# Expert weights loaded in order of use by SyncE and split plainly; the last network's weights split ahead of the first tile

**Profiler page.** The page is one execution under the profiler, slowest core; times in us unless marked ns, Lnnn a source line. Parts: engine busy times, 40 slices in busy tenths (PEclk is TensorE's granted clock), DMA queues, the critical chain, the costliest instruction groups (busy, mean ns, idle before and its releaser), DMA issues.

```text
span 1053.5 us, 21421 instructions
## 1 busy us (share of the span) xinstructions
PE 901.1 (86%) x9314; PEld 801.8 (76%) x9314; DVE 573.0 (54%) x744; ACT 499.0 (47%) x636; POOL 99.2 (9%) x103
## 2 busy tenths in 40 slices
PE   0579899999989999998287778886999999999998
PEld 0258888878878888887287777775788888888887
DVE  2588697857889778841646676551231313232221
ACT  3778767766786767521255654440221212122211
POOL 2000000000000000000215444431000000000000
PEclk9678788867886978875578988888899999999999
DMA  6131312440441341101774444402101010100000
GB/s 135 30 77 32 77 52 57 106 107 2 107 107 50 60 106 47 34 16 54 284 262 146 150 172 155 167 28 81 34 1 60 1 60 8 53 10 21 16 16 31
DMA packets 145573, 79.29 MB, mean 75 GB/s; under 512 B 127875, under 2 KB 140956, under 8 KB 143426
## 3 DMA queue, kind: packets, MB, share of 16 engines
q1 hardware_dynamic: 141122, 47.23, 17.9%
q0 software_dynamic: 4352, 30.63, 8.1%
HBM read 61.36 MB, written 17.32 MB: 75 GB/s over the span
## 4 chain that ended last, share of the span: by engine, by line
PE 77%; issue 7%; ACT 7%; DVE 6%; SPq 2%; DMA 1%; POOL 0%; POOLq 0%; DVEq 0%; ACTq 0%
PE bank L598 7%; PE scores L582 7%; PE sums_bank L582 7%; PE bank L582 7%; PE bank L392 6%; PE scores L505 5%; PE bank L338 5%; PE bank L391 4%; PE sums_bank L505 3%; PE bank L406 3%; ACT expert_w_high L813 3%; PE bank L429 3%; PE sums_bank L319 2%; PE bank L521 2%; DVE expert_w_low L1243 2%
## 5 line engine op out<-in xcount | busy, mean ns | idle before, releaser
L1024 DVE TENSOR_TENSOR arena<-arena 96x512 f32<-96x512 f32 (+1 forms) x96 | 98.4, 1083 | 7.2 <-ACT arena L715 3.4
L894 ACT ACTIVATE ffn_h_high<-arena 128x512 fp32r<-128x512 f32 x36 | 22.8, 632 | 154.3 <-DVE arena L1328 154.3
L392 PE MATMUL bank<-arena 128*128 128x48 f32 x384 | 92.8, 346 | 0.2 <-issue 0.2
L715 ACT ACTIVATE arena<-bank 96x512 f32<-96x512 f32 x96 | 54.0, 587 | 70.2 <-PE bank L338 69.9
L392 PEld LDWEIGHTS bank<-arena 128*128 128x128 f32 x384 | 79.7, 266 | 0.0
L391 PE MATMUL bank<-arena 96*128 96x48 f32 x320 | 78.5, 335 | 0.9 <-ACT arena L731 0.9
L338 PE MATMUL bank<-ident,arena 128*96 128x128 f32 x384 | 69.6, 334 | 9.4 <-DVE arena L989 8.7
L1243 DVE TENSOR_TENSOR expert_w_low<-arena,expert_w_high 128x1024 fp32r<-128x1024 f32 x24 | 48.3, 2068 | 40.8 <-ACT expert_w_high L813 40.0
L338 PEld LDWEIGHTS bank<-ident,arena 128*96 128x96 f32 x384 | 56.3, 166 | 18.2 <-DVE arena L989 10.3
L365 PE MATMUL scores<-arena 96*32 96x32 f32 x1536 | 59.2, 205 | 11.7 <-issue 8.0
L391 PEld LDWEIGHTS bank<-arena 96*128 96x128 f32 x320 | 66.9, 258 | 1.3 <-issue 1.2
(11 more groups left out here) (210 smaller groups left out, 2507.3 us busy)
## 6 DMA issues: line engine op xcount, KB each, us to landing
x_rows<-arena SPq DMA_DIRECT2D x24, 192.5 KB, 3.1
arena<-in_a_re SPq DMA_DIRECT2D x24, 192.0 KB, 3.9
arena<-in_a_im SPq DMA_DIRECT2D x24, 192.0 KB, 3.8
arena<-in_q SPq DMA_DIRECT2D x24, 192.0 KB, 3.6
arena<-in_k SPq DMA_DIRECT2D x24, 192.0 KB, 3.7
arena<-in_v SPq DMA_DIRECT2D x24, 192.0 KB, 3.7
x<-arena SPq DMA_DIRECT2D x24, 192.0 KB, 3.0
arena<-x SPq DMA_DIRECT2D x6, 768.0 KB, 5.2
```

The lines of the kernel that those rows point to most:

```text
L392: ins = pe.matmul(y, a_mats[:, hh, :], v_tok[n % 2][:, hh, :], start=(c == 0), stop=True)
L1024: return vec.tensor_tensor(dst, src, factors[m % 2][0:2 * D, :, col:col + count].unsqueeze(3).to_broadcast([2 * D, HH, count, 16]), ALU.mult)
```

**Old kernel.**

| what | value |
|---|---|
| time before, median of 3 (lowest to highest) | 1047.77 us (1045.17 to 1051.66) |
| profiled execution, own time / its span | 1055.48 us / 1053.5 us |
| TensorE matmuls busy | 901.1 us, 86% of the span |
| VectorE busy / ScalarE busy | 573.0 us, 54% / 499.0 us, 47% |
| `L813`, ScalarE, high part of a third of expert_w1 (24 of 128x1024) | 51.6 us, mean 2222 ns |
| `L820`, ScalarE, high part of expert_w2 (8 of 128x3072) | 22.1 us, mean 2764 ns |
| `L1425`, GpSimd, gather of 128 tokens (16) | 40.5 us, mean 2534 ns |
| granted TensorE clock, 480 to 520 us / 560 to 580 us / 760 us to the end | 0.50 / 0.95 / 0.99 |

**Reference program.**

```python
# attention, per step t: decays a = a_re + i*a_im, magnitude bounded by 0.999
S_re, S_im = a * S + k[t] (outer) v[t]      # 4 batches x 8 heads, 768 steps, 48 x 48 states
y[t] = q[t] @ S_re
# network of experts on x (3072, 384); 8 experts of 384 -> 1024 -> 384
do_compute = x @ w_skip > 0                 # the other tokens pass unchanged
e_idx = argmax(x @ w_gate); gate_w = its softmax share
out = x; out[do_compute] += gate_w * (relu(x @ w1[e_idx]) @ w2[e_idx])
# last network
h = np.maximum(np.maximum(x @ w1, x @ w2), x @ w3)   # 384 -> 768
return h @ w_out
```

**Modification.** The weights of an expert tile are now loaded by SyncE with plain DMAs, three for `w1` and one for `w2`, at an address read from a register. `w1` is laid out so that both engines split it in contiguous columns, its high part has two buffers, its low part is made in place, and VectorE may split each third once ScalarE has rounded it. The last network's weights are loaded in the last steps of the attention, and both engines split them before the first tile; before, they were loaded after the first two tiles' gathers were asked for, and one of the four was split in each of the first four tiles. `v_tok` moves in the arena so that those loads find free room.

```diff
-        q_tok, k_tok, v_tok = ([arena.take([HH, D]) for i in range(2)] for x in range(3))
+        q_tok, k_tok = ([arena.take([HH, D]) for i in range(2)] for x in range(2))
...
+        v_tok = [arena.take([HH, D]) for i in range(2)]
...
-        ew1_low = arena.rounded("expert_w1_low", [KC * F_], at=0)[:, :]
-        w_row = arena.take([NT], U32)
+        over_lists = arena.rounded("expert_w1_high1", [KC * F_], at=0)[:, :]
+        tile_expert = arena.take([NT], I32, parts=1)
...
-        ew1 = [arena.take([KC * F_]) for i in range(2)]
+        ew1, ew1_low = zip(*(arena.split_in_place(f"expert_w1_low{i}", KC * F_) for i in range(2)))
         ew2, ew2_low = zip(*(arena.split_in_place(f"expert_w2_low{i}", FJ * DM) for i in range(2)))
-        ew1_high = arena.rounded("expert_w1_high", [KC * F_])[:, :]
+        ew1_high = [arena.rounded("expert_w1_high0", [KC * F_])[:, :], over_lists]
...
-                    xv = ex_x[i][a][:, 0:DM].rearrange("p (m c) -> p c m", c=KC)
-                    ins = pe.transpose(et_bank[n // 4][:, n % 4 * P:n % 4 * P + P], xv[:, c, :], ident[:, :])
+                    ins = pe.transpose(et_bank[n // 4][:, n % 4 * P:n % 4 * P + P], ex_x[i][a][:, c * P:(c + 1) * P], ident[:, :])
...
-                w = [x.rearrange("p (c j m) -> p c j m", c=KC, j=FJ) for x in (ew1_high, ew1_low)]
+                w = [x.rearrange("p (c j m) -> p c j m", c=KC, j=FJ) for x in (ew1_high[i], ew1_low[i])]
...
-                act.wait_ge(ex_w1_in[t % 2], 16 * (t // 2 + 1))
-                if t > 0:
-                    act.wait_ge(up_done, 4 * t)
+                act.wait_ge(ex_w1_in[t % 2], 16 * KC * (t // 2 + 1))
+                if t > 1:
+                    act.wait_ge(up_done, 4 * (t - 1))
                 for c in range(KC):
-                    ins = act.activation(by_unit(ew1_high)[:, c], by_column(ew1[t % 2])[:, c], ACT.Copy)
-                ins.then_inc(w1_high_ready, 1)
+                    cols = slice(c * F_, (c + 1) * F_)
+                    act.activation(ew1_high[t % 2][:, cols], ew1[t % 2][:, cols], ACT.Copy).then_inc(w1_high_ready, 1)
...
             act.wait_ge(gated, 2 * N)
+            for i in range(4):
+                split_ffn_weights(i)
             with act.If(used > 0):
...
-                split_ffn_weights(t)
...
-            vec.tensor_scalar(te_sum[:, :], te_sum[:, :], float(E - 1), float(P), ALU.min, ALU.mult).then_inc(list_step, 1)
-            vec.wait_ge(list_step, 20)
-            vec.tensor_scalar(te_sum[:, :], te_sum[:, :], part_f[:, 0:1], None, ALU.add).then_inc(list_step, 1)
+            vec.tensor_scalar(tile_expert[:, :], te_sum[0:1, :], float(E - 1), None, ALU.min).then_inc(list_step, 1)
             vec.tensor_copy(tiles_used[:, :], ends[0:1, E - 1:E]).then_inc(list_step, 1)
-            vec.wait_ge(list_step, 21)
-            vec.tensor_copy(w_row[:, :], te_sum[:, :]).then_inc(list_step, 1)
...
             def split_w1(t):
-                vec.wait_ge(w1_high_ready, t + 1)
+                i = t % 2
                 for c in range(KC):
-                    ins = vec.tensor_tensor(by_unit(ew1_low)[:, c], by_column(ew1[t % 2])[:, c], by_unit(ew1_high)[:, c].bitcast(F32),
-                                            ALU.subtract)
+                    cols = slice(c * F_, (c + 1) * F_)
+                    vec.wait_ge(w1_high_ready, KC * t + c + 1)
+                    ins = vec.tensor_tensor(ew1_low[i][:, cols], ew1[i][:, cols], ew1_high[i][:, cols].bitcast(F32), ALU.subtract)
                 ins.then_inc(w1_low_ready, 1)
...
+            for i in range(4):
+                split_ffn_weights(i)
             vec.wait_ge(list_step, TILES_COUNTED)
             used = vec.value_load(tiles_used[:, :], min_val=0, max_val=NT)
...
-                split_ffn_weights(t)
...
-            def gather_w1(t):
-                if t > 1:
-                    pool.wait_ge(w1_low_ready, t - 1)
-                pool.indirect_dma_start(out=ew1[t % 2], out_offset=None, in_=w1_rows,
-                                        in_offset=off(ap=w_row[:, t:t + 1], axis=0)).then_inc(ex_w1_in[t % 2], 16)
-
-            def gather_w2(t):
-                if t > 1:
-                    pool.wait_ge(down_done, 2 * (t - 1))
-                pool.indirect_dma_start(out=ew2[t % 2], out_offset=None, in_=w2_rows,
-                                        in_offset=off(ap=w_row[:, t:t + 1], axis=0)).then_inc(ex_w2_in[t % 2], 16)
...
-            pool.memset(past[:, 3:4], 0.0).then_inc(x_asked, 1)
 
             def expert_tile(t):
                 with pool.If(used > t + 2):
-                    gather_w1(t + 2)
-                    gather_w2(t + 2)
                     gather_x(t + 2)
...
+            def load_ffn_weights(i):
+                if i < 3:
+                    sync.dma_start(fw[i].rearrange("p (c f) -> p c f", c=KC), (w1, w2, w3)[i].rearrange("(c p) f -> p c f", p=P)).then_inc(
+                        f_w_in, 16)
+                else:
+                    sync.dma_start(fw[3].rearrange("p (j d) -> p j d", j=FJ2), w_out.rearrange("(j p) d -> p j d", p=P)).then_inc(f_w_in, 16)
+
+            def load_all_ffn_weights():
+                sync.wait_ge(k_scaled, N)
+                sync.wait_ge(q_scaled, N)
+                sync.wait_ge(key_end_step, key_ends_before(N))
+                sync.wait_ge(cosine_ready, N)
+                sync.wait_ge(spans_summed, N)
+                for i in range(4):
+                    load_ffn_weights(i)
...
             for i in range(N + 3):
+                if i == N:
+                    load_all_ffn_weights()
                 if i - 3 in STEPS:
...
-            sync.wait_ge(x_asked, 1)
-            for dst, src in zip(fw, (w1, w2, w3)):
-                sync.dma_start(dst.rearrange("p (c f) -> p c f", c=KC), src.rearrange("(c p) f -> p c f", p=P)).then_inc(f_w_in, 16)
-            sync.dma_start(fw[3].rearrange("p (j d) -> p j d", j=FJ2), w_out.rearrange("(j p) d -> p j d", p=P)).then_inc(f_w_in, 16)
+            def load_w1(t):
+                if t > 1:
+                    sync.wait_ge(up_done, 4 * (t - 1))
+                expert = sync.value_load(tile_expert[:, t:t + 1], min_val=0, max_val=E - 1)
+                for c in range(KC):
+                    sync.dma_start(ew1[t % 2][:, c * F_:(c + 1) * F_], moe_w1[bass.ds(expert, 1), c * P:(c + 1) * P, :].rearrange(
+                        "e p f -> p (e f)")).then_inc(ex_w1_in[t % 2], 16)
+                return expert
+
+            def load_w2(t, expert):
+                if t > 1:
+                    sync.wait_ge(down_done, 2 * (t - 1))
+                sync.dma_start(ew2[t % 2].rearrange("p (j d) -> p j d", j=FJ), moe_w2[bass.ds(expert, 1), :, :].rearrange(
+                    "e (j p) d -> p (e j) d", p=P)).then_inc(ex_w2_in[t % 2], 16)
+
+            def load_tile(t):
+                expert = load_w1(t)
+                load_w2(t, expert)
+
+            def nested_tile(t):
+                with sync.If(used > t + 2):
+                    load_tile(t + 2)
+                    if t + 3 < NT:
+                        nested_tile(t + 1)
+
+            sync.wait_ge(gated, 2 * N)
+            sync.wait_ge(exp_done, N)
+            sync.wait_ge(list_step, TILES_COUNTED)
+            used = sync.value_load(tiles_used[:, :], min_val=0, max_val=NT)
+            for t in range(2):
+                with sync.If(used > t):
+                    load_tile(t)
+            nested_tile(0)
```

More of the change, by code:

```diff
@@ L198, in build @@
         ex_z = [[arena.take([DM]) for a in range(EA)] for i in range(2)]
-        w1_rows = moe_w1.rearrange("e (p c) f -> (e p) (c f)", c=KC)
-        w2_rows = moe_w2.rearrange("e (p j) d -> (e p) (j d)", j=FJ)
         off = bass.IndirectOffsetOnAxis
@@ L251, in build @@
         up_done, h_high, h_low, down_done, z_done = (sem(f"expert_{x}") for x in ("up_done", "h_high", "h_low", "down_done", "z_done"))
-        x_asked, f_w_in, f_w_high, f_w_low = sem("x_asked"), sem("ffn_w_in"), sem("ffn_w_high"), sem("ffn_w_low")
+        f_w_in, f_w_high, f_w_low = sem("ffn_w_in"), sem("ffn_w_high"), sem("ffn_w_low")
         f_x_in, f_out = ([sem(f"ffn_{x}{i}") for i in range(2)] for x in ("x_in", "out"))
@@ L256, in build @@
         f_up_done, f_taken = ([sem(f"ffn_{x}{i}") for i in range(3)] for x in ("up_done", "taken"))
-        HOT, TILES_COUNTED, SLOTS, IN_ROW, WHO_READY = 4, 23, 30, 37, 38
+        HOT, TILES_COUNTED, SLOTS, IN_ROW, WHO_READY = 4, 21, 28, 35, 36
         def flat(t):
@@ L272, in heads @@
             return slice(bl * H, (bl + 1) * H)
[L274 to L278, removed]
         STEPS = range(N)
@@ L1197, in _ @@
             vec.wait_ge(list_step, 19)
-            vec.tensor_scalar(te_sum[:, :], te_sum[:, :], float(E - 1), float(P), ALU.min, ALU.mult).then_inc(list_step, 1)
-            vec.wait_ge(list_step, 20)
-            vec.tensor_scalar(te_sum[:, :], te_sum[:, :], part_f[:, 0:1], None, ALU.add).then_inc(list_step, 1)
```

(21 more changed lines are left out.)

**Effect.** Change in run time: -4.4%.

The changed kernel takes 1001.17 us (median of 4 runs, 997.29 to 1006.61) against 1047.76 us (median of 4) of the kernel before. The ratio is 0.956, 95% interval 0.949 to 0.962, so the change gives 46.6 us by the medians. The forecast of 1024 us (1009 to 1039) had the direction and not the size. Ratios here leave disturbed executions out, so they are not quotients of the medians: beside the first four experiments the kernel before has a median of 1052.8 us over seven executions, and 1044.5 us over the four of them that were undisturbed.

A forecast was written before the change was run, and what follows sets the result against it. The prediction took TensorE's wait for the split of the next w1 to bound the experts' stage. Seven periods give back 31 us, the later first tile costs 6, token gathers 2: 1048 - 25 + 2 = 1025; predicted 1024 us, likely 1009 to 1039.

The forecast's parts named there:

- Main cause: Experts' stage: TensorE waits between tiles for the next w1's split; plain columns end it some 6.5 us after the up product.
- The lengths of the pieces: Split of w1: a plain piece should take about 1.1 us on VectorE and about 1.0 on ScalarE.
- The step that failed: the period: Experts' loop: a tile goes from 24.9 to 20.5 us; seven periods give back 7 x 4.4 = 31 us.
- the stretch between up products: Experts' loop: down product, 1.5 us of transposes and 0.5 us of waiting remain, about 10.5 us.
- The later first tile: Before the first tile: VectorE splits the last network's weights first, so the up product starts near 538, 6 us later.
- slack: Later expert tiles: they gain nothing from losing the last network's splits, which cost no time there.
- The gathers of tokens: Experts' stage: 2 us left for token gathers that now come last.
- The feared other side: Plain loads crowd token gathers, period stays near 25 us, attention's stores delayed 6 us: about 1060 us; slower by over 1%: 0.05.
- The sum: Whole kernel: -25 us, plus 2 us for token gathers, 1048 - 25 + 2 = 1025.

The follow-up runs named there:

- the first four experiments: Kernel before with plain columns alone 1008.34 us; changed kernel with a wait for w2's split 1068.34; experts' part alone 1008.37; last network's part alone on kernel before 1052.63.

**Why the prediction was right in direction and too small.**

The forecast was 1024 us, likely 1009 to 1039, some 24 us faster; by the medians the kernel became 46.6 us faster, to 1001.17.

- **Main cause, right.** The forecast had TensorE wait between tiles for the split of the next w1, and short pieces in plain columns close that wait. So it was: TensorE waited before each of seven up products, 4.7 us a time, while ScalarE and then VectorE read w1 in every eighth column, and plain columns by themselves are enough to close the wait. With nothing but them put into the kernel before, the pieces went from 2222 to 1048 ns on ScalarE and from 2068 to 1221 ns on VectorE, the period (from one tile's up product to the next tile's) from 24.86 to 19.18 us (18.44 with the whole change), and the time to 1008.3 us, 0.966 of the kernel before (0.957 to 0.975). Whether a signal for each piece with the strided columns left would have closed the wait as well was not tried.
- **The lengths of the pieces, right.** The forecast had 1.0 us for a plain piece on ScalarE (measured 1.05) and 1.1 on VectorE (1.22). The Trainium skill, page "Vector Engine (DVE) Microarchitecture Reference", section "Measured stream behaviour on trn2", has an operation on VectorE at 1.73 ns a column with one source hopping 4 KiB at every element, against 1.054 with all contiguous, and says that small steps cost more than large ones; here one source steps by eight elements, and 2068 / 1024 = 2.02 ns stand against 1220 / 1024 = 1.19, each with the fixed part of an instruction in it, so the measurements agree in direction and rough size.
- **The step that failed: the period, "with an up product of about 10 us the period is 20.5".** The period measured 18.44 us, so seven of them gave back 44.9 us and not 31. The term that was mis-sized is the up product: the forecast closed the wait and kept the slow up product that the wait was making. An up product took 10.1 to 11.6 us before because its first half ran at the lower clock after each idle wait (granted clock 0.72 over one of them, 582.5 to 588.4 us, and 1.00 right after). With the wait gone the loop runs at 0.99 and the up product takes 8.5 us from the second tile on, (10.4 + 6 x 8.5) / 7 = 8.8 averaged with the first, which still starts at the lower clock. That is 1.2 us a tile less than the forecast's 10, 8.5 in all. The rows for it were there before the change: the first half at 5.8 to 7.2 us, the second at 4.3. With a wait of 6.35 us put back into the changed kernel and nothing else touched, the first half was 5.8 to 7.2 us again, at a clock of 0.53 and 0.58 over two of them.
- **The same step, the stretch between up products.** It was forecast at 10.5 us and measured 18.44 - 8.78 = 9.7: the transposes took 0.9 us and not 1.5, no 0.5 us of waiting for the split was left, and 0.3 us a tile went to the tokens. In the kernel before, the first tile's six transposes took 1.5 us at a granted clock of 0.50, and a later tile's 0.96 at 1.00, so most of this too was the clock. The stretch gave 5.9 us more than forecast over seven tiles; 1.2 and 0.8 together are the missing 2.06 us a period.
- **The last tile was left out.** It has no period of its own in the sum, but its up product was slow too: its first half went from 7.22 to 4.24 us, 3.0 us more.
- **The later first tile, right.** Forecast 6 us later, measured 5.0: VectorE spent 9.95 us on the last network's splits between the list and the first tile. With that part put alone into the kernel before, the first up product came 7.8 us later and the kernel took 5.8 us longer from the list to the end. That those splits had lain in slack was right as well: without them the loop did not get shorter (24.98 against 24.86 us a period).
- **The gathers of tokens, right.** 2 us were set aside for them, and TensorE's matmuls waited 2.5 us against 1.4 before. The feared other side, loads that crowd the tokens until the period is back at 25 us, did not come: a gather landed in 6.3 to 6.5 us, up to 0.8 us after the up product had ended.
- **The sum.** From the list on, the change was forecast at -23 and measured -42.4 us. Of the 19.4 between them 13.9 are the seven periods (44.9 against the 31 of the sum, which rounds seven times 4.36 up), 2 the allowance for the tokens, whose wait is already inside the measured periods, 3.0 the last tile and 1 the first, less the 0.5 that the last network took more. The last 4 us to the 46.6 of the medians lie in the attention, whose end moved by up to 10 us between executions of one kernel; whether the early load gives any of them stays open.

**What to carry to other kernels.**

Here a wait of TensorE cost its own length and the slow matmuls after it. Where a row shows a product's first half slower than its second, put that difference on the price of the wait and give it back when the wait goes. Look at the access pattern of a split or a copy before its loads or buffers: here one change of view, alone, gave 39.7 of the 44.9 us in the loop, and the rest of a long diff added 5 to it. That one cause suffices does not make it the only cure: a run with everything but that cause removed says the other half, and it is missing here. Work moved ahead of a stage is only free if the engine that does it is idle there: the last network's splits lay in slack inside the tiles, and in front of them they made the first up product 4.6 to 7.8 us later.

**What the runs showed of the hardware.**

- The step of eight float32 elements doubled ScalarE's copy (2222 against 1050 ns for 1024 columns), more than it lengthened VectorE's subtraction (2068 against 1220 ns). Why they differ is not shown.
- Idle waits of 4.7 us (before) and 6.35 us (wait put back) both brought the lower clock; the short waits of the changed kernel, at most 0.8 us for matmuls, brought none: granted clock 1.00 from 541 to 660 us.
- The attention's end moved between 485.0 and 492.5 us in three profiles with the same instructions up to there (the changed kernel twice, the wait put back once).
